# The attention stage's gate: fp32 products in place of products of three bf16 parts

### What does this kernel compute?

```python
state = gamma[None, :, None, None] * state + np.einsum('bhd,bhe->bhde', k[:, :, t], v[:, :, t])
y[:, :, t] = scale * np.einsum('bhd,bhde->bhe', q[:, :, t], state)
...
logits = x @ w_gate                       # (3072, 512) @ (512, 8)
order = np.argsort(-logits.flatten())     # greedy: highest logit first, 384 tokens an expert
...
out[mask] = np.maximum(x[mask] @ w1[e], 0.0) @ w2[e]
...
h = x @ w_in
return np.where(h > 0.0, h, np.exp(np.minimum(h, 0.0)) - 1.0) @ w_out
```

### What does the change do?

The three bf16 parts of x and of the gate matrix go, with the copies and subtractions that make them; the gate of every tile multiplies the fp32 copy of the transposed tile, which is kept anyway, by the fp32 gate matrix. The logits no longer come as two column blocks that VectorE adds.

```diff
             def gate(n):
 
                 wait(pe, lg_ev, n)
-                high, middle, low = x_parts[n % 2]
-                for part, have in ((high, xt_h), (middle, xt_m)):
-                    pe.wait_ge(have, n + 1)
-                    for j in range(KT):
-                        mm(bank[6][:, 0:2 * E], part[:, j, :], w_gate_hm[:, j, :], start=(part is high and j == 0), stop=False)
+                pe.wait_ge(xt_sb, n + 1)
                 for j in range(KT):
-                    mm(bank[6][:, 0:E], high[:, j, :], w_gate_l[:, j, :], start=False, stop=False)
-                pe.wait_ge(xt_l, n + 1)
-                for j in range(KT):
-                    last = mm(bank[6][:, 0:E], low[:, j, :], w_gate_hm[:, j, 0:E], start=False, stop=(j == KT - 1))
+                    last = mm(bank[6][:, 0:E], x_T[n][:, P * j:P * j + P], w_gate_sb[:, j, :], start=(j == 0), stop=(j == KT - 1))
                 last.then_inc(lg_done, 1)
...
             def attend(n):
...
-                wait(pe, xt_l, n - 1)
+                wait(pe, xt_sb, n - 1)
...
-            def round_high(n):
+            def keep_xT(n):
 
                 act.wait_ge(av_done, n + 1)
-                wait(act, lg_done, n - 1)
-                copy(x_parts[n % 2][0].rearrange("p k t -> p (k t)"), xT_bank(n)[:, :]).then_inc(xt_h, 1)
-
-            def keep_xT(n):
-
                 copy(x_T[n], xT_bank(n)[:, :]).then_inc(xt_sb, 1)
...
-            def round_middle(n):
-
-                act.wait_ge(xt_r, n + 1)
-                copy(x_parts[n % 2][1].rearrange("p k t -> p (k t)"), xT_bank(n)[:, :]).then_inc(xt_m, 1)
...
             for n in range(TILES - 1):
-                round_high(n)
+                keep_xT(n)
                 if goes_on(n):
                     keep_state(n)
-                keep_xT(n)
-                round_middle(n)
...
             def keep_logits(n):
 
                 dve.wait_ge(lg_done, n + 1)
-                logits = bank[6][:, 0:2 * E]
-                link(vec.tensor_copy(lg_second[:, :], logits[:, E:2 * E]))
-                vec.scalar_tensor_tensor(out=lg[:, n, :], in0=logits[:, 0:E], scalar=0.0,
-                                         in1=lg_second[:, :], op0=ALU.add, op1=ALU.add).then_inc(lg_ev, 1)
-
-            def take_rest(n):
...
-                vec.tensor_tensor(xT_bank(n)[:, :], xT_bank(n)[:, :], high, ALU.subtract).then_inc(xt_r, 1)
-
-            def take_low(n):
...
-                vec.tensor_tensor(low, xT_bank(n)[:, :], middle, ALU.subtract).then_inc(xt_l, 1)
+                vec.tensor_copy(lg[:, n, :], bank[6][:, 0:E]).then_inc(lg_ev, 1)
...
             mask_scores(0)
-            dve.wait_ge(gate_ld, 16)
-            w_high, w_middle = w_gate_hm[:, :, 0:E], w_gate_hm[:, :, E:2 * E]
-            link(vec.tensor_copy(w_high, w_gate_sb[:, :, :]))
-            link(vec.tensor_tensor(w_gate_rest[:, :, :], w_gate_sb[:, :, :], w_high, ALU.subtract))
-            link(vec.tensor_copy(w_middle, w_gate_rest[:, :, :]))
-            vec.tensor_tensor(w_gate_l[:, :, :], w_gate_rest[:, :, :], w_middle, ALU.subtract).then_inc(gate_ok, 1)
             mask_scores(1)
...
-            take_rest(0)
-            take_low(0)
...
             for n in range(2, TILES):
-                take_rest(n - 1)
                 if n < TILES - 1:
                     mask_scores(n + 1)
                 keep_logits(n - 2)
...
-                take_low(n - 1)
```

More of the change, by code:

```diff
@@ L163, in build @@
         x_out = [scores[r // 2][:, 512 * (r % 2):512 * (r % 2) + 512] for r in range(4)] + [a[:, :] for a in q_dec + k_dec]
[L164 to L167, removed]
         w_gate_sb = sb_early("w_gate_sb", [P, KT, E])
@@ L183, in build @@
         h_pos = [sb(f"h_pos{r}", [P, CAP]) for r in range(2)]
-        lg_second = sb("lg_second", [P, E])
+        act_warm = sb("act_warm", [P, E])
         lg = sb("lg", [P, TILES, E])
@@ L235, in build @@
         ceil_e = sb("ceil_e", [P, E])
-        c_ld, tables_ld, gate_ld, gate_ok = sem("c_ld"), sem("tables_ld"), sem("gate_ld"), sem("gate_ok")
+        c_ld, tables_ld, gate_ld = sem("c_ld"), sem("tables_ld"), sem("gate_ld")
         q_table_ld, q_tables_ok = sem("q_table_ld"), sem("q_tables_ok")
@@ L250, in build @@
         kdec_ok, qdec_ok, st_done, state_ok = sem("kdec_ok"), sem("qdec_ok"), sem("st_done"), sem("state_ok")
-        av_done, xt_sb, tr_done, x_ev, xt_h, xt_r, xt_m, xt_l, lg_done, lg_ev = (
-            sem("av_done"), sem("xt_sb"), sem("tr_done"), sem("x_ev"), sem("xt_h"), sem("xt_r"), sem("xt_m"), sem("xt_l"),
-            sem("lg_done"), sem("lg_ev"))
+        av_done, xt_sb, tr_done, x_ev, lg_done, lg_ev = (
+            sem("av_done"), sem("xt_sb"), sem("tr_done"), sem("x_ev"), sem("lg_done"), sem("lg_ev"))
         init_ok = sem("init_ok")
@@ L500, in _ @@
                 if n == 2:
-                    pe.wait_ge(gate_ok, 1)
+                    pe.wait_ge(gate_ld, 16)
                 gate(n - 2)
@@ L751, in _ @@
             act.wait_ge(init_ok, 1)
-            copy(lg_second[:, :], zeros[:, 0:E])
+            copy(act_warm[:, :], zeros[:, 0:E])
             for n in range(TILES - 1):
-                round_high(n)
+                keep_xT(n)
                 if goes_on(n):
                     keep_state(n)
-                keep_xT(n)
-                round_middle(n)
                 if feature_tile(n) is not None:
@@ L881, in keep_logits @@
                 dve.wait_ge(lg_done, n + 1)
-                logits = bank[6][:, 0:2 * E]
-                link(vec.tensor_copy(lg_second[:, :], logits[:, E:2 * E]))
-                vec.scalar_tensor_tensor(out=lg[:, n, :], in0=logits[:, 0:E], scalar=0.0,
-                                         in1=lg_second[:, :], op0=ALU.add, op1=ALU.add).then_inc(lg_ev, 1)
-            def take_rest(n):
-                dve.wait_ge(xt_h, n + 1)
-                dve.wait_ge(xt_sb, n + 1)
-                high = x_parts[n % 2][0].rearrange("p k t -> p (k t)")
-                vec.tensor_tensor(xT_bank(n)[:, :], xT_bank(n)[:, :], high, ALU.subtract).then_inc(xt_r, 1)
-            def take_low(n):
-                dve.wait_ge(xt_m, n + 1)
-                _, middle, low = [part[:, :, :].rearrange("p k t -> p (k t)") for part in x_parts[n % 2]]
-                vec.tensor_tensor(low, xT_bank(n)[:, :], middle, ALU.subtract).then_inc(xt_l, 1)
+                vec.tensor_copy(lg[:, n, :], bank[6][:, 0:E]).then_inc(lg_ev, 1)
             def mask_scores(n):
```

### Where does the old version spend its time?

The page is one execution under the profiler, slowest core; times in us unless marked ns, Lnnn a source line. Parts: engine busy times, 40 slices in busy tenths (PEclk is TensorE's granted clock), DMA queues, the critical chain, the costliest instruction groups (busy, mean ns, idle before and its releaser), DMA issues.

```text
span 999.1 us, 19079 instructions
## 1 busy us (share of the span) xinstructions
PE 978.1 (98%) x6708; PEld 880.5 (88%) x6708; DVE 613.9 (61%) x1542; ACT 522.1 (52%) x1065; POOL 376.1 (38%) x300
## 2 busy tenths in 40 slices
PE   7999889999999999999999999999999999999997
PEld 6899758989998999888998999899989998899996
DVE  5867566576567756675667666766577566742322
ACT  3666514455545553656355635554455536563653
POOL 4776012234423443243424342444234333434332
PEclk9999879999999999999999999999999999999999
DMA  9996447041004100230005000410041003200000
GB/s 351 323 318 236 185 152 287 1 170 32 31 0 158 42 21 10 78 122 0 31 0 199 0 31 0 168 31 31 0 168 31 31 0 113 86 2 31 1 1 32
DMA packets 33063, 87.59 MB, mean 88 GB/s; under 512 B 2944, under 2 KB 4096, under 8 KB 33024
## 3 DMA queue, kind: packets, MB, share of 16 engines
q1 hardware_dynamic: 25728, 68.19, 18.9%
q0 software_dynamic: 3840, 12.59, 3.9%
q10 hardware_dynamic: 3456, 6.29, 1.7%
HBM read 74.47 MB, written 12.58 MB: 87 GB/s over the span
## 4 chain that ended last, share of the span: by engine, by line
PE 93%; DVE 2%; DMA 2%; ACT 1%; issue 1%; POOL 0%; POOLq 0%; SPq 0%; ACTq 0%; DVEq 0%
PE bank L586 14%; PE bank L588 13%; PE bank L587 13%; PE bank L612 9%; PE bank L611 9%; PE bank L610 9%; PE bank L600 5%; PE bank L602 5%; PE bank L601 4%; PE bank L413 2%; PE bank L444 2%; PE bank L454 1%; PE bank L440 1%; PE bank L567 1%; PE bank L488 1%
## 5 line engine op out<-in xcount | busy, mean ns | idle before, releaser
L586 PE MATMUL bank<-sb_yTh,sb_w_in_h 128*128 128x384 f32 x512 | 176.9, 346 | 0.0
L588 PE MATMUL bank<-sb_yTh,sb_w_in_l 128*128 128x384 f32 x512 | 172.3, 337 | 0.0
L587 PE MATMUL bank<-sb_yTl,sb_w_in_h 128*128 128x384 f32 x512 | 171.9, 336 | 0.0
L1351 POOL TENSOR_TENSOR sb_wb1l<-sb_w_out_raw,sb_wb1h 128x512 fp32r<-128x512 f32 x63 | 86.7, 1376 | 181.9 <-ACT sb_wb1h L711 181.8
L1351 POOL TENSOR_TENSOR sb_wb0l<-sb_w_out_raw,sb_wb0h 128x512 fp32r<-128x512 f32 x64 | 91.0, 1422 | 166.7 <-ACT sb_wb0h L711 166.7
L1131 DVE SCALAR_TENSOR_TENSOR bank<-bank,sb_h_pos 128x384 f32<-128x384 f32 x128 | 72.2, 564 | 87.9 <-ACT bank L812 84.7
L808 ACT ACTIVATE sb_h_neg<-bank 128x384 f32<-128x384 f32 x128 | 62.7, 490 | 82.2 <-PE bank L588 81.7
L586 PEld LDWEIGHTS bank<-sb_yTh,sb_w_in_h 128*128 128x128 f32 x512 | 96.4, 188 | 2.5
L587 PEld LDWEIGHTS bank<-sb_yTl,sb_w_in_h 128*128 128x128 f32 x512 | 96.3, 188 | 2.4
L588 PEld LDWEIGHTS bank<-sb_yTh,sb_w_in_l 128*128 128x128 f32 x512 | 96.1, 188 | 0.0
L1351 POOL TENSOR_TENSOR sb_wb1l<-sb_w_raw,sb_wb1h 128x512 fp32r<-128x512 f32 x32 | 41.3, 1290 | 92.0 <-ACT sb_wb1h L711 92.0
(11 more groups left out here) (279 smaller groups left out, 2609.0 us busy)
## 6 DMA issues: line engine op xcount, KB each, us to landing
sb_w_raw<-in_moe_w SPq DMA_DIRECT2D x14, 2048.0 KB, 10.5
sb_qk_in<-in_qk SPq DMA_DIRECT2D x24, 512.0 KB, 6.7
sb_kv_in<-in_kv SPq DMA_DIRECT2D x24, 512.0 KB, 5.7
sb_w_in_raw<-in_w_in SPq DMA_DIRECT2D x16, 256.0 KB, 5.7
sb_w_out_raw<-in_w_out SPq DMA_DIRECT2D x16, 256.0 KB, 9.7
x_rows<-sb_scores ACTq DMA_DIRECT2D x12, 256.0 KB, 2.0
sb_w_raw<-in_moe_w SPq DMA_DIRECT2D x4, 512.0 KB, 3.9
sb_w_raw<-in_moe_w SPq DMA_DIRECT2D x2, 1024.0 KB, 9.1
```

Of the source, the lines that this page charges most:

```text
L586: mm(o, high[:, j, :], a[0][:, j, :], start=(j == 0), stop=False)
L587: mm(o, high[:, j, :], a[1][:, j, :], start=False, stop=False)
L588: last = mm(o, low[:, j, :], a[0][:, j, :], start=False, stop=(j == KT - 1))
L1351: gp.tensor_tensor(wb[i % 2][1][:, :], raw, wb[i % 2][0][:, :].bitcast(F32), ALU.subtract).then_inc(wb_lo, 1)
```

### How long did it take before?

| what | value |
|---|---|
| median of 3 runs | 997.36 us (994.44 to 1003.11) |
| the profiled execution's own time | 1000.88 us |
| its span in the trace | 999.1 us |
| TensorE busy, of the span | 978.1 us (98%) |
| VectorE / ScalarE / GpSimd busy | 613.9 / 522.1 / 376.1 us |
| TensorE waits in 0 to 112 us, the largest | 2.2 (start), 1.8 (a load of k and v), 1.8 us (issue) |

### What was expected?

The prediction took TensorE to bound the attention stage: 9.4 us more for the fp32 gates, less 2.5 us of returned waits, net +7 us with none hidden, gave 1004 us, range 998 to 1010.

### What happened to the run time?

Change in run time: +2.6%.

The changed kernel takes 1021.59 us (median of 4, 1021.19 to 1026.11) against 997.65 us: a ratio of 1.0256, 95% interval 1.0223 to 1.0289. The forecast was 1004 us.

A forecast was written before the change was run, and what follows sets the result against it.

The forecast's parts named there:

- TensorE sets the pace in the attention, and what leaves VectorE and ScalarE is beside the path: Attention: TensorE busy 20.00 and 19.56 of 20 us; about 1.2 us a tile off ScalarE, 1.4 off VectorE mostly don't count.
- The fp32 gate holds TensorE 0.81 us, 0.41 us more than the bf16 one, 9.4 us for 23 tiles: Each attention tile's gate on TensorE: 8 fp32 passes take 0.81 us against 0.40 for 16 bf16 products; 9.4 us in all.
- About 2.5 us of waits come back in the attention: Attention: TensorE's waits for ScalarE's late state and the gate's low part go; 0.1 us a tile, 2.5 us in all.
- the 0.50 and 0.59 us: TensorE waits in the attention: 0.50 us in one tile for ScalarE's state, 0.59 after the last tile for the gate's low part.
- None of it is hidden, net +7 us, 1004 us: End of attention: expert selection starts only after the last gate, so the net +7 us shows in full, 1004 us.
- its two terms: Attention: 9.4 us more on TensorE for the fp32 gates, and 2.5 us of waits returned.
- The strongest way to the slower side, 1010 us,: Attention gates: no waits return, each fp32 gate costs 0.97 us, 0.57 more a tile, 13 us; slower by over 1% 0.23.

The follow-up runs named there:

- three padded versions: The changed kernel with 94 semaphore increments ahead of VectorE's loop (1003.13 us), with 256 (1019.38 us), and with 94 and half the gate's products (997.26 us).

### Why was the prediction wrong?

The main cause of the measured slowdown is not the gate. It is that VectorE's program became 94 instructions shorter ahead of its loop over the experts (393 instead of 487), and the loop, itself unchanged, came to stand where each jump back, as the runs are read here, has to fetch its code again: VectorE idle for 2.3 to 2.6 us at each of five jumps, TensorE waiting behind it, 15.5 us of the 20.6 us between the two traces. With 94 instructions that do nothing put back the changed kernel takes 1003.1 us instead of 1021.6; with 162 put into the kernel before, so that 649 stand ahead of the loop, it goes from 997.3 to 1018.6 us.

- *TensorE sets the pace in the attention, and what leaves VectorE and ScalarE is beside the path.* Right for the attention: a full tile went from 4.06 to 4.56 us, by what the gate holds TensorE longer. The step that failed stands here: taking the instructions off VectorE was counted as removed work of no worth, and its program as something without a length. The prediction had no term for anything behind the attention, neither in the sum nor among its rivals; the loop there measured 15.5 us more.
- *The fp32 gate holds TensorE 0.81 us, 0.41 us more than the bf16 one, 9.4 us for 23 tiles.* The mechanism was right, the size a little low: it was read off a gate followed by a transpose, and within a tile the next product's loads start 0.89 us after the gate's. That is 0.49 us more a tile, 11.3 us. Halving the number of products brought a full tile to 4.11 us.
- *About 2.5 us of waits come back in the attention.* They did go: idle times like the 0.50 and 0.59 us that the prediction named are no longer there. From the fourth tile's scores on, 19 tiles took 8.0 us more (82.3 instead of 74.3), 0.42 a tile, which is 0.49 less 0.07 that came back; up to the last gate it is 8.3 us. The last gate still came 11.9 us later in the trace, because the first tiles ran slowly in that execution (from the second scores to the fourth 14.4 us instead of 11.2), which no term of the prediction holds and no run explains.
- *None of it is hidden, net +7 us, 1004 us.* For the gate alone this came out near: the changed kernel with the 94 instructions put back, which has the fp32 gate and VectorE's loop at its old place, took 1003.1 us, and 7.0 us more span than the kernel before among runs with a granted clock of 0.995 or more. That it fits so closely owes something to luck: with its two terms as measured in the attention, 11.3 us less some 2 us of waits, the sum would have been about +9. The miss is the loop over the experts, and beside it some 3 us of the slow first tiles.
- *The strongest way to the slower side, 1010 us,* put a larger price on the same gate. The true one lay on another engine, more than 250 us later.

What could have been seen in the diff: it removes 94 instructions from an engine whose program goes on to run a loop of 300. The Trainium skill would have named the risk ("Runtime: NRT & Kernel Launch", "Instruction fetch mechanics"): a taken branch out of the two blocks that are held has to fetch its target first. The price stands in the traces here: a pass of the loop of 105.4 us became 107.5 to 107.8 us, and about 109.1 where TensorE's clock also fell to half soon after its idle time.

Left open: by what rule a place is good. Places 256 instructions apart behaved alike, which fits blocks of 256 and any divisor of it; only three places were tried. Blocks of 256 counted from the start of VectorE's program would not do: the slow loop behind 393 instructions would lie in two of them and the fast one behind 487 in three. Where blocks begin no run shows. Open too is why the selection of the tokens ran longer at half clock with the bf16 gate: from 105 to 140 us the mean granted clock was 0.71 in the kernel before and 0.76 with 162 instructions added to it, and with the fp32 gate 1.00, and 0.95, 0.90 and 1.00 in its three padded versions. From the last gate to the second expert's loads the two took 102.4 and 101.8 us, the four with the fp32 gate 95.7 to 97.2; this gave back some of the attention's loss in the traces, and no run was made to settle it. The trace of the kernel before had a mean clock of 0.985, and other runs of that kernel had up to 0.997.

### What carries over to other kernels?

A change that adds or removes instructions ahead of a loop can change the time of the loop without touching it: compare the time of one pass in both traces first, and look at the queues that carry instructions before explaining a slower pass by data, memory or clock. An engine that idles behind a loop's jump with nothing to wait for is the sign, and some empty instructions ahead of the loop (94 here) both test the reading and can mend it. In a stage that one engine fills, operations that make that engine work longer are paid nearly in full, here 0.42 of 0.49 us a tile, however much work the others lose.

### What did the runs show of the hardware?

- A jump back in VectorE's loop of 300 instructions costs nothing visible with 487 instructions ahead of it, and 2.3 to 2.6 us of VectorE's time with 393 or 649; five packets of 8 KB then pass an instruction queue in each pass.
- TensorE idled for 1.7 to 2.0 us at each such jump of the changed kernel. In three of the five passes its granted clock then fell to half for 3.4 us, which makes the pass 1.2 to 1.7 us longer again (109.06 to 109.18 us instead of 107.50 and 107.84). The length of the idle time alone doesn't decide it: behind the longest, 1.98 us, the clock stayed at 1.00.
- Four fp32 products with 128 x 128 weights and 8 columns are 8 passes and held TensorE 0.89 us ahead of the next product, two of them 0.44 us; sixteen bf16 products with the same weights and 8 or 16 columns held it 0.40 us.
